# First MLP's leaky ReLU in full on ScalarE and VectorE, low halves on VectorE and GpSimd, no linear product

## The diff under test

The linear product goes: its weights' load, its 16 matmuls in the prologue, its split and its three matmuls in every block. The leaky ReLU is made in full: ACT writes 0.01 h to a tile g1 in SBUF, DVE takes the max of it and h, ACT copies that to the high part, and the low part is the difference of two SBUF tiles, by DVE for tiles 1, 4, 7, 10, 13 and 15 and by POOL for the other ten. The weights that POOL splits are split in quarters, and those of w1_in (all but the first), w2_in and w2_out within iteration 0.

```diff
+LOW1_BY_DVE = (1, 4, 7, 10, 13, 15)
+LOW1_BY_POOL = tuple(s for s in range(FC) if s not in LOW1_BY_DVE)
+SPLIT_W1I_SLOT = {0: 1, 2: 2, 5: 3}
+SPLIT_W2I_SLOT = {1: 0, 3: 1, 4: 2, 6: 3}
+SPLIT_W2O_SLOT = {8: 0, 9: 1, 10: 2, 11: 3}
+        g1 = [stage[KC - 2][:, n * TB:(n + 1) * TB] for n in range(RING)]
+        def low1(j, s):
+            tiles, made = (LOW1_BY_DVE, g1_low_by_dve) if s in LOW1_BY_DVE else (LOW1_BY_POOL, g1_low_by_pool)
+            return made, j * len(tiles) + tiles.index(s) + 1
 # POOL, prologue: w_out in quarters, then the first quarter of w_in; no w2_in, w2_out here
+            for n in range(QUARTERS):
+                split_weight(W1O_RAW, w1o_hi, w1o_lo, w1o_loaded, w1o_hi_done, w1o_split, n)
+            split_queries(1)
+            split_w1_in(0)
 # POOL, slot s, after pT_lo and ahead of g2_lo
+                    if do.mlp1 and s in LOW1_BY_POOL:
+                        pool.wait_ge(g1_hi_done, j * FC + s + 1)
+                        nc.gpsimd.tensor_tensor(g1_lo[s % RING][:], g1[s % RING],
+                                                g1_hi[s % RING][:].bitcast(F32),
+                                                ALU.subtract).then_inc(g1_low_by_pool, 1)
+                    if do.first:
+                        ...  (the quarters of w_in, w2_in, w2_out by the tables above)
 # ACT, slot s
-                        if not (isinstance(j, int) and n < RING):
-                            act.wait_ge(g1_used, n - RING + 1)
-                        nc.scalar.activation(g1_hi[s % RING][:], h1[s % HBANKS], ACT.Relu).then_inc(g1_hi_done, 1)
+                        if s >= RING:
+                            act.wait_ge(*low1(j, s - RING))
+                        elif not (isinstance(j, int) and j == 0):
+                            act.wait_ge(*low1(j - 1, FC + s - RING))
+                        nc.scalar.activation(g1[s % RING], h1[s % HBANKS], ACT.Copy, scale=LEAK).then_inc(leak_done, 1)
 ...  (ACT: the second MLP's ramp of tile s)
+                    if do.mlp1:
+                        g1_high(s)   # waits for g1_made and g1_used; Copy g1 -> g1_hi, SBUF to SBUF
 ...
-                    nc.scalar.activation(x2_hi[:], sum1, ACT.Copy, scale=1.0 - LEAK).then_inc(x2_hi_done, 1)
+                    nc.scalar.activation(x2_hi[:], sum1, ACT.Copy).then_inc(x2_hi_done, 1)
 # DVE, slot s
-                        dve.wait_ge(g1_hi_done, j * FC + s + 1)
-                        nc.vector.scalar_tensor_tensor(g1_lo[s % RING][:], h1[s % HBANKS], 0.0,
-                                                       g1_hi[s % RING][:].bitcast(F32),
-                                                       ALU.max, ALU.subtract).then_inc(g1_split, 1)
+                        dve.wait_ge(leak_done, j * FC + s + 1)
+                        nc.vector.tensor_tensor(g1[s % RING], h1[s % HBANKS], g1[s % RING],
+                                                ALU.max).then_inc(g1_made, 1)
 ...  (DVE: bend and above of the second MLP's tile s)
+                    if do.mlp1 and s in LOW1_BY_DVE:
+                        dve.wait_ge(g1_hi_done, j * FC + s + 1)
+                        nc.vector.tensor_tensor(g1_lo[s % RING][:], g1[s % RING], g1_hi[s % RING][:].bitcast(F32),
+                                                ALU.subtract).then_inc(g1_low_by_dve, 1)
 # PE, prologue
-            for f in range(FC):
-                fs = slice(f * P, (f + 1) * P)
-                last = nc.tensor.matmul(lin_sum, W1IT_RAW[:, fs], W1O_RAW[:, fs], start=(f == 0), stop=(f == FC - 1))
 # PE, slot s
-                        pe.wait_ge(g1_split, n - HBANKS + 1)
+                        pe.wait_ge(g1_made, n - HBANKS + 1)
 ...
-                    if s == 0:
-                        product(sum1, lin_hi[:], lin_lo[:], x_hi[:], x_lo[:], True, False)
-                    pe.wait_ge(g1_split, j * FC + s + 1)
+                    pe.wait_ge(*low1(j, s))
                     product(sum1, w1o_hi[:, fs], w1o_lo[:, fs], g1_hi[s % RING][:], g1_lo[s % RING][:],
-                                   False, s == FC - 1).then_inc(g1_used, 1)
+                            s == 0, s == FC - 1).then_inc(g1_used, 1)
```

More of the change, by code:

```diff
@@ L109, in every_iteration, with build @@
         iteration(j, parts(j))
-def build(nc, qT, kvT, w_sr, w1_in, w1_inT, w1_out, w2_in, w2_out, outT):
+def build(nc, qT, kvT, w_sr, w1_in, w1_out, w2_in, w2_out, outT):
     ctx = ExitStack()
@@ L127, in build @@
         assert FF + 2 * SUB * KEYS <= (KC - 2) * FF
-        W1O_RAW, W1IT_RAW, W1I_RAW, W2I_RAW, W2O_RAW = stage[:5]
+        W1O_RAW, W1I_RAW, W2I_RAW, W2O_RAW = stage[:4]
         w1i_hi, w1i_lo = sb("w1i_hi", FF, F32R), sb("w1i_lo", FF, F32R)
@@ L132, in build @@
         w2o_hi, w2o_lo = sb("w2o_hi", FF, F32R), sb("w2o_lo", FF, F32R)
-        lin_hi, lin_lo = sb("lin_hi", P, F32R), sb("lin_lo", P, F32R)
         kT_hi, kT_lo = sb("kT_hi", KEYS, F32R), sb("kT_lo", KEYS, F32R)
@@ L182, in build @@
         first_probsT = [*h1, *h2, sum1, sum2]
-        lin_sum = attn[:, TB:TB + P]
         second_scores = hidden[:, HBANKS * TB:HBANKS * TB + KEYS]
@@ L209, in build @@
         kv_loaded = [sem(f"kv_loaded{n}") for n in range(KC * HALVES)]
-        w1i_loaded, w1o_loaded, w1it_loaded = sem("w1i_loaded"), sem("w1o_loaded"), sem("w1it_loaded")
+        w1i_loaded, w1o_loaded = sem("w1i_loaded"), sem("w1o_loaded")
         w2i_loaded, w2o_loaded = sem("w2i_loaded"), sem("w2o_loaded")
@@ L219, in build @@
         w2i_split, w2o_split = sem("w2i_split"), sem("w2o_split")
-        lin_ready, lin_hi_done, lin_split = sem("lin_ready"), sem("lin_hi_done"), sem("lin_split")
         q_loaded = sem("q_loaded")
@@ L233, in build @@
         squares_ready, pT_moved = sem("squares_ready"), sem("pT_moved")
-        h1_ready, g1_hi_done, g1_split, g1_used = (
-            sem("h1_ready"), sem("g1_hi_done"), sem("g1_split"), sem("g1_used"))
+        h1_ready, leak_done, g1_made, g1_hi_done = sem("h1_ready"), sem("leak_done"), sem("g1_made"), sem("g1_hi_done")
+        g1_low_by_dve, g1_low_by_pool, g1_used = sem("g1_low_by_dve"), sem("g1_low_by_pool"), sem("g1_used")
         h2_ready, ramp_done, bent_done, g2_done, g2_hi_done, g2_split, g2_used = (
@@ L260, in _ @@
             load_weight(0, w1_out, w1o_loaded)
-            load_weight(1, w1_inT, w1it_loaded)
-            load_weight(2, w1_in, w1i_loaded)
+            load_weight(1, w1_in, w1i_loaded)
             sp.wait_ge(q_split, 1)
             sp.dma_start(q_raw[:], qT[:, TB:2 * TB]).then_inc(q_loaded, 16)
-            load_weight(3, w2_in, w2i_loaded)
-            load_weight(4, w2_out, w2o_loaded)
+            load_weight(2, w2_in, w2i_loaded)
+            load_weight(3, w2_out, w2o_loaded)
             def load_queries(a):
@@ L276, in move_squares @@
                 if isinstance(a, int) and a == BY_PE:
-                    sp.wait_ge(w1i_split, QUARTERS)
-                    sp.wait_ge(w2i_split, 1)
+                    sp.wait_ge(w2i_split, QUARTERS)
+                    sp.wait_ge(w2o_split, QUARTERS)
                 for i in range(QUADS):
@@ L309, in split_queries, with split_weight, split_w1_in @@
                                         ALU.subtract).then_inc(q_split, 1)
-            def split_weight(raw, hi, lo, loaded, hi_done, split):
+            def split_weight(raw, hi, lo, loaded, hi_done, split, n):
+                ns = slice(n * FF // QUARTERS, (n + 1) * FF // QUARTERS)
                 pool.wait_ge(loaded, 16)
[L314 to L321, removed]
+                nc.gpsimd.tensor_copy(hi[:, ns], raw[:, ns]).then_inc(hi_done, 1)
+                pool.wait_ge(hi_done, n + 1)
+                nc.gpsimd.tensor_tensor(lo[:, ns], raw[:, ns], hi[:, ns].bitcast(F32),
+                                        ALU.subtract).then_inc(split, 1)
+            def split_w1_in(n):
                 ns = slice(n * FF // QUARTERS, (n + 1) * FF // QUARTERS)
@@ L325, in _ @@
                                         ALU.subtract).then_inc(w1i_split, 1)
-            split_weight(W2I_RAW, w2i_hi, w2i_lo, w2i_loaded, w2i_hi_done, w2i_split)
-            split_queries(2)
-            split_weight(W2O_RAW, w2o_hi, w2o_lo, w2o_loaded, w2o_hi_done, w2o_split)
+            split_queries(0)
+            for n in range(QUARTERS):
+                split_weight(W1O_RAW, w1o_hi, w1o_lo, w1o_loaded, w1o_hi_done, w1o_split, n)
+            split_queries(1)
+            split_w1_in(0)
             def iteration(j, do):
@@ L338, in iteration @@
                         split_queries(3)
+                    if do.mlp1 and s in LOW1_BY_POOL:
[4 more added lines that the diff above has]
+                    if do.first:
+                        if s in SPLIT_W1I_SLOT:
+                            split_w1_in(SPLIT_W1I_SLOT[s])
+                        if s in SPLIT_W2I_SLOT:
+                            split_weight(W2I_RAW, w2i_hi, w2i_lo, w2i_loaded, w2i_hi_done, w2i_split,
+                                         SPLIT_W2I_SLOT[s])
```

(36 more changed lines are left out.)

## The computation

```python
# attention: q (12288 x 128); keys = values = 768 rows, 4x4 mean of kv @ w_sr
a = softmax(q @ k.T / sqrt(128));  x = a @ v
# first MLP, 128 -> 2048 -> 128
h = x @ w_in;   g = np.maximum(0.01 * h, h);   x = g @ w_out
# second MLP, 128 -> 2048 -> 128
h = x @ w2_in;  g = where(h >= 1, h, where(h <= -1, 0, (h + 1)**2 / 4));  out = g @ w2_out
```

## Baseline

| | |
|---|---|
| time, median of 3 | 1333.66 us (1333.29 to 1334.1) |
| profiled execution | 1334.05 us, span 1332.3 us |
| PE busy | 1309.5 us, 98% |
| DVE busy | 1060.8 us, 80% |
| ACT busy | 944.8 us, 71% |
| POOL busy | 790.6 us, 59% |
| chain that ended last | PE 96%, DVE 2%, ACT 1%, DMA 1% |
| granted TensorE clock | full throughout |

### Its profile

How to read it: one execution, slowest core, us unless ns; L and a number is a source line. 1 busy time by engine, 2 the same in 40 slices (tenths; PEclk the granted TensorE clock), 3 DMA queues, 4 the chain that set the end, 5 groups by cost and what they waited for, 6 DMA issues and landing times.

```text
span 1332.3 us, 20350 instructions
## 1 busy us (share of the span) xinstructions
PE 1309.5 (98%) x5792; PEld 1065.2 (80%) x5792; DVE 1060.8 (80%) x1619; ACT 944.8 (71%) x1692; POOL 790.6 (59%) x556
## 2 busy tenths in 40 slices
PE   5999999999999999999999999999999999999998
PEld 4778888888888888888888888888888888888886
DVE  6688988878788787787787877878878778787776
ACT  2677867768677676686776777767768677676666
POOL 2627467476574664755747647467376574674646
PEclk9999999999999999999999999999999999999999
DMA  9011220220201202102012021020220211202000
GB/s 364 17 26 42 53 64 0 63 55 8 63 21 42 55 8 63 47 16 63 12 51 55 8 63 38 25 63 3 60 55 8 63 29 34 56 3 54 6 3 16
DMA packets 26424, 59.11 MB, mean 44 GB/s; under 512 B 6688, under 2 KB 6816, under 8 KB 25760
## 3 DMA queue, kind: packets, MB, share of 16 engines
q1 hardware_dynamic: 26400, 58.81, 15.9%
HBM read 17.89 MB, written 6.29 MB: 18 GB/s over the span
## 4 chain that ended last, share of the span: by engine, by line
PE 96%; DVE 2%; ACT 1%; DMA 1%; issue 0%; SPq 0%; POOL 0%; POOLq 0%
PE sums L657 14%; PE sums L653 14%; PE sums L654 14%; PE hidden L653 13%; PE hidden L657 13%; PE hidden L654 13%; PE attn L657 5%; PE attn L653 5%; PE attn L654 5%; DVE probs L532 1%; DMA stages<-kvT 1%; DVE neg_max L487 0%; DVE probs L544 0%; ACT probs L360 0%; PE sums L678 0%
## 5 line engine op out<-in xcount | busy, mean ns | idle before, releaser
L342 POOL TENSOR_TENSOR g_lo<-stages,g_hi 128x512 fp32r<-128x512 f32 x384 | 528.6, 1377 | 486.0 <-ACT g_hi L410 483.4
L591 DVE SCALAR_TENSOR_TENSOR g_lo<-hidden,g_hi 128x512 fp32r<-128x512 f32 x384 | 261.8, 682 | 171.9 <-ACT g_hi L424 168.8
L424 ACT ACTIVATE g_hi<-hidden 128x512 fp32r<-128x512 f32 x384 | 229.9, 599 | 229.2 <-PE hidden L657 222.3
L566 DVE SCALAR_TENSOR_TENSOR stages<-stages 128x512 f32<-128x512 f32 x368 | 300.8, 817 | 22.2 <-ACT stages L441 20.7
L583 DVE TENSOR_TENSOR stages<-hidden,stages 128x512 f32<-128x512 f32 x384 | 265.3, 691 | 12.7
L441 ACT ACTIVATE stages<-hidden 128x512 f32<-128x512 f32 x368 | 221.2, 601 | 67.7 <-PE hidden L657 39.9
L410 ACT ACTIVATE g_hi<-stages 128x512 fp32r<-128x512 f32 x384 | 242.0, 630 | 22.6 <-DVE stages L583 22.4
L335 POOL TENSOR_TENSOR pT_lo<-stages,pT_hi 128x512 fp32r<-128x512 f32 x132 | 214.9, 1628 | 0.0
L657 PE MATMUL sums<-g_lo,w2o_hi 128*128 128x512 f32 x384 | 151.9, 396 | 0.8 <-POOL g_lo L342 0.7
L653 PE MATMUL hidden<-x_hi,w1i_lo 128*128 128x512 f32 x384 | 151.9, 396 | 0.8 <-ACT x_hi L378 0.8
L653 PE MATMUL sums<-g_hi,w2o_lo 128*128 128x512 f32 x384 | 151.5, 395 | 1.1 <-ACT stages L418 1.1
(11 more groups left out here) (112 smaller groups left out, 2050.3 us busy)
## 6 DMA issues: line engine op xcount, KB each, us to landing
stages<-stages SPq DMA_DIRECT2D x352, 96.0 KB, 2.1
q_raw<-qT SPq DMA_DIRECT2D x24, 256.0 KB, 2.7
stages<-kvT SPq DMA_DIRECT2D x12, 512.0 KB, 9.5
outT<-stages SPq DMA_DIRECT2D x24, 256.0 KB, 2.0
stages<-w_out SPq DMA_DIRECT2D x2, 1024.0 KB, 14.0
stages<-w_in SPq DMA_DIRECT2D x2, 1024.0 KB, 14.0
stages<-w_inT SPq DMA_DIRECT2D x1, 1024.0 KB, 13.9
probs<-w_sr SPq DMA_DIRECT2D x1, 64.0 KB, 1.8
```

The costliest lines, as they stand in the source:

```text
L342: nc.gpsimd.tensor_tensor(g2_lo[s % RING][:], g2[s % RING], g2_hi[s % RING][:].bitcast(F32), ALU.subtract).then_inc(g2_split, 1)
L424: nc.scalar.activation(g1_hi[s % RING][:], h1[s % HBANKS], ACT.Relu).then_inc(g1_hi_done, 1)
L566: nc.vector.scalar_tensor_tensor(g2[s % RING], g2[s % RING], 1.0, g2[s % RING], ALU.min, ALU.mult).then_inc(bent_done, 1)
L591: nc.vector.scalar_tensor_tensor(g1_lo[s % RING][:], h1[s % HBANKS], 0.0, g1_hi[s % RING][:].bitcast(F32), ALU.max, ALU.subtract).then_inc ...
```

## On the chip

Change in run time: +20.4%.

The changed kernel takes 1607.2 us, median of four runs (1602.27 to 1607.28), against 1333.58 us of the kernel before in the same session: ratio 1.2042, 95% interval 1.2028 to 1.2057, 273.6 us longer. That is slower, as forecast, but far above the forecast range (1375 to 1465 us).

The account below looks back on a forecast made before the run. The prediction took PE, 98% busy, to set the time. Its sum was 1333.7 - 17 (block matmuls) - 2 (prologue) + 95 (POOL's run) + 21 (block's end) = 1431 us; about 1430 expected, between 1375 and 1465 us.

Parts of the forecast that it names:

- POOL's gapless run: POOL, 589.66 to 609.96: g1's low parts of tiles 8, 9, 11, 12 stall PE 4.3 us in 22 blocks, 95 us.
- the engines' sums still fit: Per block, added work fits: ACT about 8 us on 38, DVE 4 on 42, POOL 13 on 31.
- the removed matmuls: PE, linear product: three matmuls fewer, 0.7 us per block, save 17 us over 24 blocks.
- The 2 us more that were forecast for the prologue: Prologue: 16 small matmuls removed, which may only fill a wait, 0 to 4 us; 2 us saved in the sum.
- tile 15 at the block's end: Block's end: DVE's low part of tile 15 ends at 616.3 against 615.44; 0.9 us x 24 = 21 us lost.
- slots 0 to 6 have slack: Slots 0 to 6 of a block have a slack of some microseconds; no loss was counted there.

Follow-up runs that it names:

- the best placement found: Changed kernel with ACT's high copy behind the exponentials, tile 15 first at the block's end, low parts of tiles 7 to 12, 14, 15 on DVE: 1450.37 us.

## Afterwards

### Why the forecast had the right sign and the wrong size

**Main cause, shown.** The change makes g1, the first MLP's activation, in SBUF, and its low parts (the rest beside the high part rounded to fp32r) as a separate pass, of which POOL gets ten per block and DVE six. Without these low parts the changed kernel takes 1375 us in place of 1607: 232 of the 274 us. In sum POOL's and DVE's work (1139 and 1259 us busy) would fit even into the old 1333 us, DVE's barely, but it does not fit where it falls: between slots 7 and 12 POOL was already working without a gap on other low parts, and PE uses a tile two slots after it is made. With the four low parts left out that POOL makes in this stretch, the kernel took 1500 us, 107 fewer.

**Where the forecast failed.** It counted two stalls of PE per block, behind POOL's gapless run and at the block's end, 4.3 and 0.9 us, and held that otherwise the engines' sums still fit. Both were in the right place and too small, because it took an operation's length from places where DVE and POOL do not disturb each other: the trace shows 6.7 and 1.7 us. And three things stood in its sum as nothing: exponentials that come late behind ACT's new copy (42 us counted), the half clock after long waits (14 us came back without it), and iteration 0 (16 us).

**Right place, wrong size: POOL's run.** The forecast laid the four additional operations into POOL's gapless run and expected a stall of 4.3 us per block, ending at tile 12. The trace shows waits of 2.53 us at tile 8 and 2.52 us at tile 12, 22 x 5.05 = 111 us where 95 were forecast. The run sets PE back by more than these waits: from tile 8's first matmul to tile 12's PE took 13.95 us before and 18.10 now, 4.15 more, of which the half clock fills 1.5. With the 2.53 us that is 6.7 us per block, or 147 us. The forecast took 1.26 us per low part; in this stretch each holds POOL for 1.68 to 1.70 us (an operation lasts 1.53 us on average), and the three between the two tiles make 5.1 us in place of 3.8. A row of the kernel before had shown such lengths, for the low parts of the transposed probabilities in the same run:

```profile
L335 POOL TENSOR_TENSOR pT_lo<-stages,pT_hi 128x512 fp32r<-128x512 f32 x132 | 214.9, 1628 | 0.0
```

**Right: the removed matmuls.** Forecast at 17 us; with these three matmuls per block taken out of the kernel before, 15 us. The 2 us more that were forecast for the prologue did not come: x of block 0 is there 1.2 us later than before.

**Right place, wrong size: tile 15 at the block's end.** The forecast took 0.7 us for DVE's low part, from a row of an operation with one input in PSUM. The new one reads two SBUF tiles while POOL reads SBUF, and lasted 1.57 us: PE waited 1.69 us and not 0.9, 41 us over 24 blocks and not 21. With tile 15 put first on ACT and DVE, 46 us came back.

**Missing: DVE and POOL hold each other up.** The groups show it through the whole kernel: DVE's bend (the second MLP's min and product, two SBUF inputs) went from 817 to 1018 ns, while the max, with one input in PSUM, stayed at 680 to 690 ns. Its row of before:

```profile
L566 DVE SCALAR_TENSOR_TENSOR stages<-stages 128x512 f32<-128x512 f32 x368 | 300.8, 817 | 22.2 <-ACT stages L441 20.7
```

On POOL the same holds: among its subtractions of 128x512 that the timeline lists singly between 160 and 1390 us, the 114 that met no such operation of DVE lasted 1.27 to 1.31 us, and all the longer ones, up to 1.84 us, overlapped one. The forecast called the engines' sums sufficient by durations of the kernel before (DVE 42 + 4 us per block). The Trainium skill, "SBUF — State Buffer", Who interferes with whom, says that a DVE instruction with two SBUF inputs contends with a GpSimd one that reads SBUF, and one with at most one SBUF input, outside the 2-port modes, does not. The trace agrees: 817 to 1018 ns against 680 to 690. With low parts moved to DVE it gets tight: with all sixteen there the kernel took 1548 us, and in the best placement found, 1450 us, DVE was busy 55.3 us of a block of 59.3 us.

**Missing: the scores.** ACT's new copy stands ahead of the exponentials and waits itself for DVE's max, so PE waited 1.91 us per block for exponentials, 42 us in 22 blocks. The forecast said that slots 0 to 6 have slack and did not look at what stands behind the new copy in ACT's order. Without low parts, moving the copy behind the exponentials took the time from 1375 to 1332 us, 33 of it in the 22 blocks and 9 in iteration 0, so the whole chain of leak (ACT's 0.01 h), max and copy costs little when it is placed well. In the complete changed kernel the same move gave 18 us, some 10 of them in iteration 0.

**Missing: the clock.** After tile 8's wait in nearly every block, and after tile 12's in every other one, the granted clock fell to half for some 3 us, and matmuls started 0.43 us apart. Counted as lost starts that is 1.5 us each time, about 45 us in 22 blocks. But this count is not its price: with the two waits filled by matmuls whose product nobody reads, the mean clock rose from 0.961 to 0.992 and only 14 us came back. Only the stretches after tile 12's wait cost time, which shows in the changed kernel itself: its blocks take 65.5 us with and 64.0 us without one, and 64.1 us when both waits are filled. After tile 8's wait POOL sets the pace, and a faster PE only meets its next wait earlier.

**Missing: iteration 0.** It grew from 38.0 to 54.1 us; the forecast summed steady blocks only. Splitting the weights in quarters has little part in it (alone it costs 2 us). With the copy moved behind the exponentials, and nothing else, it took 44.2 us, so most of it is the copy's place; without low parts it took 50.5 us, and 41.4 us with the copy moved as well.

**The sum.** 111 for the two waits, 41 for tile 15, 42 for the exponentials, 45 for the half clock, some 20 for the other slower starts (mostly the second matmul after each wait, which starts 0.1 us late) and 17 for prologue and iteration 0, less 15, give 261 us against 268 between the profiled executions. As a count of where PE lost its time it nearly closes, with the last two iterations read only in part; as a list of what each cause costs it doesn't, because the waits lie close behind one another: taking one away gave between a third (the clock) and all (tile 15) of its count.

### What to carry to other kernels

When an in-order engine gets additional work, don't compare its busy share with the period: find its gapless stretches, lay the new operations into them, and compare the end of each with the moment at which the bottleneck engine wants it. Do the same for what stands behind the new instruction in every engine's order, here the exponentials behind a copy that waits for another engine. Take durations from rows with the same operand places: for DVE an SBUF input in place of a PSUM one took an operation from 0.69 us to up to 1.57 us while POOL was reading SBUF.

### What the runs showed of the hardware that was not expected

- A wait of 2.36 us of PE was followed by 3.3 us at half clock, which began 1.5 us after the work had resumed; from block to block it began between at once and 1.6 us after. Waits of the same length did not always have it: tile 12's, 2.3 to 2.5 us, had it in every other block. The wait of 1.95 us with four low parts left out had it in about half of the blocks too, and the wait of 1.52 us at the changed kernel's block's end in none of the steady ones.
- POOL's subtraction of 128x512 took mostly either 1.29 or some 1.72 to 1.78 us and DVE's with two SBUF inputs from 0.67 to 1.85 us, with the same shapes; the longer ones occur where both engines work at once.
- Filling PE's waits with matmuls whose product nobody reads restored the clock and made the kernel 14 us faster, although PE did 400 matmuls more.
